# The last batch's tokens enter the first expert pass by one-hot products, and token slots are filled by scatters

## The diff under test

The one-hot table of slots goes. Each tile's slot numbers (the expert's base, added by a product with ones, plus the rank) are converted to int32 and GpSimd scatters the token numbers to a table in DRAM, one indirect DMA of 4 bytes per token for each of the twenty tiles. The table in DRAM is zeroed first, token t is stored as t + 1, and row 0 of x in DRAM is zero.

For the first window only the tokens of the first three batches are gathered (x_early), from the table as it stands after those batches. The last batch's rows come from SBUF: ScalarE rounds them to late_hi, VectorE makes late_lo, VectorE makes a one-hot mask of 320 columns for each of the five chunks (in_column), and TensorE adds mask products of both parts to the transposed early rows in the same PSUM banks: 5 chunks x 4 slices x 2 parts. All idle products between attention and the expert loop are gone. Each later window loads its 3 x 112 slot entries from DRAM ahead of its gather. The gates' arithmetic moves into the first window's body, and expert 1's weights are loaded only after the last rows of x are stored.

```diff
+    x_dram = nc.dram_tensor("x_tokens", (N + 1, D), f32, kind="Internal").ap()
...
+    slots_dram = nc.dram_tensor("token_of_slot", (NSLOT, 1), f32, kind="Internal").ap()
...
+                    if e == 0:
+                        for c in range(C):
+                            sp.wait_ge(x_stored[c], 16 * B + 16)
...
-            def gather_window(n):
-
-                if isinstance(n, int) and n == 0:
-                    now = slots
-                else:
-                    slot = pool.value_load(win_slots[0:1, bass.ds(n, 1)], min_val=0, max_val=NS)
-                    nc.gpsimd.tensor_copy(slots_now[:], slots[:, bass.ds(slot, WB)]).then_inc(slot_now, 1)
-                    pool.wait_ge(slot_now, n)
-                    pool.sem_inc(alone_pool, 1)
-                    now = slots_now
+            def store_tokens(t):
+
+                r = ROWS[t % C]
+                pool.indirect_dma_start(slots_dram, bass.IndirectOffsetOnAxis(ap=slot_of[0:r, t:t + 1].bitcast(u32), axis=0),
+                                        token[0:r, t:t + 1], None).then_inc(token_stored, 16)
+
+            def load_tokens(n):
+
+                slot = 0
+                if not (isinstance(n, int) and n == 0):
+                    slot = pool.value_load(win_slots[0:1, bass.ds(n, 1)], min_val=0, max_val=E * SPAN)
+                pool.dma_start(tokens_now[0:R, :], slots_dram[bass.ds(slot, WB * R), :].rearrange("(i r) one -> r (i one)", r=R),
+                               allow_slow_non_contiguous=True).then_inc(tokens_in, 16)
+                pool.wait_ge(tokens_in, n * 16 + 16)
+                pool.sem_inc(alone_pool, 1)
+
+            def gather_window(n, to, rows, landed):
+
+                nc.gpsimd.tensor_copy(slots_now[0:R, :], tokens_now[0:R, :]).then_inc(slot_now, 1)
+                pool.wait_ge(slot_now, n + 1)
+                pool.sem_inc(alone_pool, 1)
                 for i in range(WB):
-                    pool.indirect_dma_start(x_blk[0:R, i, :].bitcast(f32), None, x_dram,
-                                            bass.IndirectOffsetOnAxis(ap=now[0:R, i:i + 1].bitcast(u32), axis=0)
-                                            ).then_inc(x_first[i] if now is slots else x_in, 16)
-
-
-            pool.wait_ge(rows_ready, 1)
-            for c in range(TOGETHER):
-                nc.gpsimd.tensor_scalar(in_row[:, (B - 1) * C + c, :], row[:], rows[:, c:c + 1], None,
-                                        ALU.is_equal).then_inc(placed_late, 1)
+                    pool.indirect_dma_start(to[0:R, i, :].bitcast(f32), None, rows,
+                                            bass.IndirectOffsetOnAxis(ap=slots_now[0:R, i:i + 1].bitcast(u32), axis=0)
+                                            ).then_inc(landed[i], 16)
+
+            pool.wait_ge(none_stored, 16)
+            for b in range(B - 1):
+                pool.wait_ge(slot_ready, b + 1)
+                for c in range(C):
+                    store_tokens(b * C + c)
+
+
+            pool.wait_ge(token_stored, 16 * (B - 1) * C)
+            load_tokens(0)
+            for c in range(C):
+                pool.wait_ge(x_stored[c], 16 * B)
+            pool.wait_ge(zero_stored, 16)
+            gather_window(0, x_early, x_dram[0:1 + (B - 1) * S, :], x_first)
+
+            pool.wait_ge(slot_ready, B)
+            for t in range(NT - C, NT):
+                if t >= NT - 2:
+                    pool.wait_ge(slot_ready, B + t - (NT - 3))
+                store_tokens(t)
             for c in range(C):
                 pool.wait_ge(x_stored[c], 16 * B + 16)
-            pool.wait_ge(slots_ready, 1)
-            gather_window(0)
+            pool.wait_ge(token_stored, 16 * NT)
             pool.wait_ge(starts_ready, 1)
             pool.wait_ge(cols_ready, 1)
 
             def body(e, s, b, first):
 
+                load_tokens(b + 1)
                 pool.wait_ge(xb_turned, b * DC + DC)
                 pool.sem_inc(alone_pool, 1)
-                gather_window(b + 1)
+                gather_window(b + 1, x_blk, x_dram, [x_in] * WB)
...
+            def round_x(c):
+
+                r = ROWS[c]
+                act.wait_ge(x_ready, (B - 1) * C + (c + 1))
+                nc.scalar.copy(late_hi[0:r, c, :], x_tok[0:r, c, :]).then_inc(late_hi_done, 1)
...
+                if first and e == 0:
+                    act.wait_ge(exp_in, 1)
+                    nc.scalar.activation(r_e[1][:], r_e[0][:], ACT.Exp).then_inc(exp_out, 1)
+                    act.wait_ge(exp_in, 2)
+                    nc.scalar.activation(r_t[4][:], r_t[3][:], ACT.Exp, scale=-1.0).then_inc(exp_out, 1)
                 relu(NPU)
                 if first and e > 0:
                     stage_high(e - 1, 1)
                 relu(NPU + 1)
-                if first:
+                if first and e == 0:
                     act.wait_ge(cols_ready, 1)
+                    act.wait_ge(gates_made, 1)
+                    act.wait_ge(token_stored, 16 * NT)
...
+            def rank_tiles(b, n, step):
+
                 dve.wait_ge(batch_ranked, b + 1)
...
+                nc.vector.tensor_reduce(hots_sum[:], hots[:, 0:n, :].rearrange("p c e -> p e c"), X, ALU.add).then_inc(tile_step, 1)
+                step(nc.vector.tensor_tensor(ranks_x[:, 0:n, :], plog[:, 2 * E:(2 + n) * E].rearrange("p (c e) -> p c e", e=E),
+                                             hots[:, 0:n, :], ALU.mult), 2)
                 nc.vector.tensor_tensor(hot_sum[:], hot_sum[:], hots_sum[:], ALU.add)
...
+                step(nc.vector.tensor_reduce(ranks[:, 0:n], ranks_x[:, 0:n, :], X, ALU.add), 1)
+                nc.vector.tensor_copy(slot_of[:, bass.ds(b * C, n)], ranks[:, 0:n]).then_inc(slot_ready, 1)
+
+            def find_column(c, rank):
+
+                r = ROWS[c]
+                nc.vector.tensor_scalar(in_column[0:r, c, :], column[0:r, :], rank[0:r, :], None,
+                                        ALU.is_equal).then_inc(column_ready, 1)
+
+            def last_step(ins, count):
+
+                last_steps[0] += count
+                ins.then_inc(tile_step, 1)
+                dve.wait_ge(tile_step, (B - 1) * STEPS_B + last_steps[0])
+
+            def late_low(c, done):
+
+                r = ROWS[c]
+                dve.wait_ge(late_hi_done, c + 1)
+                nc.vector.tensor_tensor(late_lo[0:r, c, :], x_tok[0:r, c, :], late_hi[0:r, c, :], ALU.subtract).then_inc(done, 1)
+
+            def rank_and_choose(b, n, t):
+
                 lg = logits[:, t, 0:E]
...
+                rank_tiles(b, n, last_step)
+                find_column(0, ranks[:, 0:1])
+                late_low(0, late_lo_first)
                 keep_logits(b, n)
...
                 dve.wait_ge(logits_kept, t + 1)
...
+                last_step(nc.vector.tensor_reduce(top1[:], lg, X, ALU.max), 1)
                 nc.vector.scalar_tensor_tensor(out=cand[:], in0=lg, scalar=top1[:], in1=rev[:],
                                                op0=ALU.is_ge, op1=ALU.mult).then_inc(tile_step, 1)
...
+                find_column(1, ranks[:, 1:2])
+                last_steps[0] += 1
+                dve.wait_ge(tile_step, (B - 1) * STEPS_B + last_steps[0])
+                last_step(nc.vector.tensor_reduce(pick1[:], cand[:], X, ALU.max), 1)
                 nc.vector.tensor_scalar(hot_now[:], cand[:], pick1[:], None, ALU.is_equal).then_inc(hot_ready, 1)
...
                 keep_hot(t, P)
...
+                late_low(1, late_lo_first)
+                find_column(2, ranks[:, 2:3])
...
+                find_column(C - 2, rank1)
+                late_low(2, late_lo_first)
...
-            find_slot(NT - 1, step)
-            place_rows(NT - 1, ROWS[-1])
+            find_column(C - 1, rank1)
+            late_low(C - 1, late_lo_dve)
+            late_low(C - 2, late_lo_dve)
+            nc.vector.tensor_copy(slot_of[:, NT - 1:NT], rank1[:]).then_inc(slot_ready, 1)
...
-            place_rest()
-
+            def turn_window(b, d, src):
+                dve.wait_ge(xb_hi, b * DC + (d + 1))
+                nc.vector.tensor_tensor(x_lo[:, d, :], src[:, 0:W], x_hi[:, d, :], ALU.subtract).then_inc(xb_lo, 1)
+
+            for d in range(DC):
+                turn_window(0, d, py[d])
...
+                    if first and e == 0 and f < 2:
+                        first_low(UE - 2 + f, UE - 2 + f)
+                if first and e == 0:
+                    make_gates()
...
+            def early_rows(d):
+
+                for i in range(WB):
+                    nc.tensor.matmul(py[d][:, i * R:(i + 1) * R].bitcast(f32r), x_early[0:R, i, d * P:(d + 1) * P], ident_r[0:R, 0:R],
+                                     is_transpose=True, start=(i == 0), stop=False, skip_group_check=True)
+
+            def late_rows(c, d, part, last=False):
+
+                r = ROWS[c]
+                return nc.tensor.matmul(py[d][:, 0:W0], part[0:r, c, d * P:(d + 1) * P], in_column[0:r, c, :],
```

(176 more changed lines are left out.)

180 lines of the change are left out of this document (27 added, 153 removed).

## The program it belongs to

```python
# q, k, v: (4, 8, 576, 64); N = 2304 tokens, D = 512, E = 8 experts, F = 1024
ret = scores * Dmat                    # scores = q k^T / 8, Dmat = gamma^(i-j), lower triangle
x = (ret @ v)                          # -> (2304, 512) tokens
logits = x @ w_gate
e_idx = argmax(logits, axis=1)
for e in range(E):
    h = relu(x[e_idx == e] @ w1[e])
    out[e_idx == e] = gate_w * eom[:, e] * (h @ w2[e])
a = out @ w_a                          # (2304, 1536)
b = out @ w_b
result = (a * b) @ w_out               # (2304, 512)
```

## Baseline

| | |
|---|---|
| time, median of 3 runs | 769.31 us (769.31 to 770.47) |
| profiled execution, its own time | 769.75 us |
| its span | 767.8 us |
| PE busy | 753.4 us (98%) |
| PE weight loads busy | 702.0 us (91%) |
| DVE busy | 481.4 us (63%) |
| ACT busy | 276.5 us (36%) |
| POOL busy | 76.3 us (10%) |
| mean granted TensorE clock | 0.996 |

### Profiler output for the unedited kernel

How to read it: one execution, slowest core, us unless ns; L and a number is a source line. 1 busy time by engine, 2 the same in 40 slices (tenths; PEclk the granted TensorE clock), 3 DMA queues, 4 the chain that set the end, 5 groups by cost and what they waited for, 6 DMA issues and landing times.

```text
span 767.8 us, 14714 instructions
## 1 busy us (share of the span) xinstructions
PE 753.4 (98%) x5368; PEld 702.0 (91%) x5370; DVE 481.4 (63%) x931; ACT 276.5 (36%) x501; POOL 76.3 (10%) x106
## 2 busy tenths in 40 slices
PE   9999989999999999999999999999999999999996
PEld 6888868999999999999899999999999999999994
DVE  5678886677576676666567777547654555544371
ACT  3554543465464554533132333211321221221021
POOL 2000022101101110100011100301110030111003
PEclk9999999999999999999999999999999999999999
DMA  9999837397788789697732767775444576444402
GB/s 174 235 229 252 227 110 225 107 366 265 253 310 288 238 299 313 209 352 280 304 130 78 264 260 292 294 291 203 155 188 152 191 258 236 170 173 172 171 1 82
DMA packets 116629, 168.81 MB, mean 220 GB/s; under 512 B 63980, under 2 KB 83471, under 8 KB 116559
## 3 DMA queue, kind: packets, MB, share of 16 engines
q1 hardware_dynamic: 111149, 156.90, 60.6%
q0 software_dynamic: 4176, 10.92, 4.4%
q10 hardware_dynamic: 1234, 0.07, 0.1%
HBM read 131.34 MB, written 36.54 MB: 219 GB/s over the span
## 4 chain that ended last, share of the span: by engine, by line
PE 91%; DVE 3%; SPq 2%; issue 1%; ACT 1%; DMA 1%; POOLq 0%; POOL 0%; DVEq 0%; ACTq 0%
PE pz L2113 34%; PE po L2138 19%; PE py L2058 14%; PE pu L2047 9%; PE pu L2029 3%; PE pscore L1802 2%; PE pout L1872 2%; PE pu L2037 2%; PE pq L1825 1%; SPq L583 1%; DMA k_in<-in_k_dram 1%; PE pk L1825 1%; PE pstate_bank L1858 1%; PE px L1999 1%; PE pq L1790 1%
## 5 line engine op out<-in xcount | busy, mean ns | idle before, releaser
L2113 PE MATMUL pz<-x_hi,w_hi 128*128 128x384 f32 x504 | 170.2, 338 | 0.2 <-DVE u L1661 0.2
L2113 PE MATMUL pz<-x_hi,w_lo 128*128 128x384 f32 x504 | 169.9, 337 | 0.0
L2113 PE MATMUL pz<-x_lo,w_hi 128*128 128x384 f32 x504 | 169.5, 336 | 0.0
L1661 DVE TENSOR_TENSOR u<-pz,p 128x384 f32<-128x384 f32 x72 | 40.1, 558 | 115.9 <-PE pz L2113 115.9
L2113 PEld LDWEIGHTS pz<-x_hi,w_hi 128*128 128x128 f32 x504 | 94.5, 188 | 3.2 <-DVE u L1661 0.6
L2113 PEld LDWEIGHTS pz<-x_lo,w_hi 128*128 128x128 f32 x504 | 94.7, 188 | 0.7
L2113 PEld LDWEIGHTS pz<-x_hi,w_lo 128*128 128x128 f32 x504 | 94.6, 188 | 0.0
L1084 ACT COPY p<-pz 128x384 f32<-128x384 f32 x36 | 17.3, 481 | 212.2 <-PE pz L2113 212.2
L2138 PE MATMUL po<-wo_hi,g_hi 128*128 128x512 f32 x216 | 84.2, 390 | 0.0
L2138 PE MATMUL po<-wo_hi,g_lo 128*128 128x512 f32 x216 | 84.2, 390 | 0.0
L2138 PE MATMUL po<-wo_lo,g_hi 128*128 128x512 f32 x216 | 84.1, 389 | 0.0
(11 more groups left out here) (266 smaller groups left out, 1313.4 us busy)
## 6 DMA issues: line engine op xcount, KB each, us to landing
land<-in_moe_w_dram SPq DMA_DIRECT2D x64, 512.0 KB, 7.6
w_hi<-bilinear_weights SPq DMA_DIRECT2D x31, 896.0 KB, 4.6
w_lo<-bilinear_weights SPq DMA_DIRECT2D x31, 896.0 KB, 6.9
bilinear_weights<-w_hi SPq DMA_DIRECT2D x12, 896.0 KB, 10.1
bilinear_weights<-w_lo SPq DMA_DIRECT2D x12, 896.0 KB, 11.3
wo_land<-in_moe_w_out_dram SPq DMA_DIRECT2D x18, 512.0 KB, 3.9
q_in<-in_q_dram SPq DMA_DIRECT2D x32, 128.0 KB, 3.2
k_in<-in_k_dram SPq DMA_DIRECT2D x32, 128.0 KB, 3.4
```

The lines of the kernel that those rows point to most:

```text
L1661: nc.vector.tensor_tensor(dst, pz[n % 2][:, 0:T], more, ALU.add).then_inc(z_kept_dve, 1)
L2113: ins = nc.tensor.matmul(pz[n % 2][:, 0:T], w, m, start=(k in FRESH and j == 0 and i == 0), stop=(j == DH2 - 1 and i == 2), skip_group_che ...
```

## A guess before measuring

A serial chain between attention's last chunk and the first expert pass keeps TensorE from useful work; behind it TensorE is full. 769.3 - 4.6 + 1 - 1 + 1.8 gives about 766.5 us, range 762.5 to 772.

## Timing with the edit

Change in run time: +4.9%.

The changed kernel takes 806.75 us (median of 4 runs, 806.18 to 811.54), where the kernel before takes 769.78 us beside it (769.31 to 770.47). The ratio is 1.0493, with a 95% interval of 1.0452 to 1.0535: 37 us slower. The profiled execution took 806.18 us, its span is 804.3 us.

A forecast was written before the change was run, and what follows sets the result against it.

The forecast's parts named there:

- The first product would come at 116.5 us, 4.6 us earlier: Passage from attention to experts: last batch's gather leaves the serial chain, so the first weight product starts 4.6 us earlier.
- The bounds of the windows: End of the remaining chain before the expert loop: ready at about 116 us, first product at 116.5.
- The added masks and low parts: Before the window bounds: three low parts at 0.67 us apiece and masks add some 2.5 us.
- The clock would cost 1 us more without the idle products: Last stretch before the expert pass: granted clock already 0.66; without idle products it may cost 1 us more.
- Less VectorE work in attention would give back up to 1 us: Attention: less work on VectorE gives back up to 1 us.
- The second window would wait 1 to 2 us: Second window's gather: a load before it, an earlier request and later bounds spend 7 us of slack; 1 to 2 us wait.
- the estimate of 4 to 7: Before the second window's gather: loading 336 single numbers takes 4 to 7 us, since it meets the weight loads.
- The strongest other way: Early gather lands after 107 us behind fifteen scatters, the chain slides, second window's wait grows to 5 us: 772 us.
- the early gather runs beside attention: Attention: the first window's early gather overlaps it, leaving the last batch to 40 short products, some 6 us, half in idle time.

## Looking back

### Why the prediction was wrong

**The main cause** of the 37 us is a cost that the prediction did not count: the scatters' 4-byte writes to neighbouring slots. The changed kernel took 806.75 us. With all twenty scatters left out and the rest of the change in place the kernel took 770.03 us, the same as before (ratio 1.0006, 0.9986 to 1.0026). With scatters of the same number and size into a spare table it took 804.25 us (one run) where neighbouring slots lie 4 bytes apart, and 779.57 us (one run) where they lie 64 bytes apart. So of the 37 us some 25 hang on neighbouring rows lying 4 bytes apart and not 64 (804.25 - 779.57 = 24.7). Some 9.5 hang on the scatters at either distance (779.57 - 770.03); with 4-byte rows 512 bytes apart, at 779.22 us, the trace shows 7.5 us of that at the first weight product, since the scatters stand ahead of the early gather on GpSimd. The remaining 2.5 us, between the changed kernel and the spare table at 4 bytes, were not taken apart: the runs without real routing differ from the changed kernel in more than the table, and single runs of the changed kernel differ by more than that.

**How it works, as far as the runs show.** A tile's 128 tokens go to eight experts, and those of one expert have consecutive slots: by my estimate from the code 16 neighbours or so, 64 bytes. While such scatters are under way, the traffic of 50 to 60 us falls from 252 to 67 GB/s, and q loads land 8.2 us after issue where they took 3.4. VectorE waits 11.4 us for q, and TensorE stands 11.1 us in the second batch. In the third and the last it stands again, and the third group of scatters, landed only at 128.4 us, holds back the early gather. TensorE's granted clock falls behind each of these gaps, to 0.62 from 60 to 70 us and to 0.59 from 125 to 130 us, where it was 1.00 before; the loss holds this too. How the loads are held up stays open: in the changed kernel an ordinary packet took 83 ns instead of 25, but with the 4-byte rows in the spare table, where the loads were as late, it took 32 ns, and half as many packets were moved as before the change. Also open is what in the distance counts: that neighbouring rows share 64 bytes, or that all rows fall into 83 KB instead of 1.3 MB. The distance is shown, the mechanism inside the memory path is not.

The Trainium skill, in "DMA: Bandwidth & Descriptors", section Specifications, says that transfers should have 512 bytes or more for full rate, since the DMA engine reads, modifies and writes below that. In the time of the kernel no such price showed: at a distance of 512 bytes, 4-byte rows took 779.22 us and 512-byte rows 779.21 us, while going from 64 to 4 bytes of distance cost 24.7 us with rows of 4 bytes. No run here measured the rate of the scatters themselves. The Trainium skill, on the same page in "Queues, rings and completion order", has each DMA engine take turns between the queues that have work for it. That the ordinary loads on another queue slowed down with the scatters agrees with engines that are shared, but turns alone do not explain the size: the scatters' packets took 1.9% of the engines' time.

**Point by point.**

- *The first product would come at 116.5 us, 4.6 us earlier.* In the changed kernel it came at 153.93, 32.8 us later. Without the scatters it came at 119.04, 2.1 us earlier: the direction was right, the size was not. The last chunk's logits started at 108.80 and not at 105.86, since attention itself was 1.2 us later by the fourth chunk (logits at 104.58 against 103.35) and TensorE then waited 1.5 us for the early gather, whose rows stand ahead of them. The bounds of the windows came at 117.3 instead of the 116 that was forecast. The added masks and low parts, put at 2.5 us, made the way from these logits to the bounds only 0.7 us longer (8.45 against 7.75). And the bounds did not end last: TensorE placed late rows until 118.2 and then waited for their rounding, so the product came 1.8 us behind the bounds and not 0.5.
- *The clock would cost 1 us more without the idle products.* Without the scatters it cost nothing: the granted clock was 1.00 in 110 to 115 and 115 to 120 us, against 0.66 before in the latter. TensorE was busy for 5.00 of the 5 us from 110 to 115, with late rows, where it had been for 2.98 before. In the changed kernel the clock fell behind the waits, to 0.50 in 140 to 145 us.
- *Less VectorE work in attention would give back up to 1 us.* The prediction named no row for this term. VectorE did have less to do (6.64 us from 50 to 60 us without the scatters, 7.34 before), but nothing came back: the fourth chunk's logits of the last batch were 1.2 us later than before.
- *The second window would wait 1 to 2 us, as a load of single numbers stands before its gather.* It waited 0.4 us without the scatters and 0.7 us in the changed kernel. GpSimd stood 5.2 us (changed kernel) and 5.7 us (without scatters) for the load, inside the estimate of 4 to 7, and the gather landed after 4.1 us in the changed kernel where 7.9 was taken over from before. The mechanism is real: where the first product was brought forward by 3.8 us, by putting the last logits ahead of the early rows, the wait grew to 2.3 us, and the kernel took 806.41 us, no less.
- *The strongest other way: the early gather lands late behind fifteen scatters, and since its transposes stand ahead of the last logits the whole chain slides, 772 us.* The slide was right in its form. With the scatters 64 or 512 bytes apart it is what happens, at 779 us: TensorE waits 7.2 us at 512 bytes, and the clock falls behind the wait. It was priced too low, it was the smaller part, and the wait of the second window did not grow to 5 us with it; it was 0.7 us at 512 bytes.

**The step that failed** is the sentence that the early gather runs beside attention. It put the twenty scatters at nothing, without a reason; that they carry few bytes (2304 times 4) is none. In its place the runs show 36.7 us for them (806.75 with them, 770.03 without), of which 24.7 go away when neighbouring rows lie 64 bytes apart. The profile before gave a warning that the prediction did not use: its DMA share was 0.86 or more in nine of the first ten stretches of 10 us, so anything that slows the traffic there must show in the loads. It could not tell the price of the scatters, and the 772 us for the other way rested on one small part of it. The range should have been far wider on that side.

What stays open: without the scatters the kernel is 1.9 us ahead at the last window's transposes (341.5 against 343.4), but no faster in the end. In its profiled execution the first bilinear product waits 1.3 us for a w_lo load, and the rest goes behind it. Its runs lie between 767.80 and 773.81 us, so a single profile cannot settle 2 us.

### What to carry to other kernels

Bytes do not price a scatter. Ask how close together its rows land: here 4-byte writes next to one another in DRAM throttled the ordinary loads and stores while they were under way, and placing them 64 bytes apart was enough to end that. And before work is moved "beside" a stage, look at the DMA share of that stage, at what stands behind the moved work on the same queue, and at what stands behind its result in the order of the engine that consumes it.

### What the runs showed of the hardware

- Scatters of up to 128 rows of 4 bytes: with rows 4 bytes apart the DMA traffic of 50 to 60 us was 107 GB/s (67 in the changed kernel), with rows 64 bytes apart 245, with rows 512 bytes apart 243, and without scatters 246.
- The harm does not show on the queue that does it. The scatters' queue took 1.9% of the engines' time from 44 to 60 us, while the traffic fell from 253 to 107 GB/s. A queue's own share in the DMA view was no measure of what it cost.
- A DMA share near or above 1 does not mean that much is moved: 1.49 stood beside 67 GB/s, 1.07 beside 252. The same stall can also show as a low share: 0.57 stood beside 107 GB/s with the 4-byte rows in a spare table.
